# Query units of an attention stage reordered on TensorE, the first dense rows turned one unit earlier, and GpSimd's weight split started later

## The diff under test

In a query unit, TensorE now does transpose_phi for both groups of heads first, then project for two units ahead (only the first query unit keeps project in front), then transpose_raw, then numerators. ScalarE takes the exponentials of the next batch's first key unit behind the last query unit's evac_phi instead of ahead of it. In the last batch, three of the four steps of transpose_x move from the last query unit to the one before, with their evac_x on ScalarE, and the first of them on VectorE. GpSimd starts to load and split weights when the last key unit of the first batch has been summed; before, it started when the third key tile had arrived.

```diff
--- before.py
+++ after.py
@@ -322,7 +322,7 @@
                     pieces = [(src[c * P:(c + 1) * P, cols], hi[c][:, cols], lo[c][:, cols])
                               for src, hi, lo in ((w_gate, wg_hi, wg_lo), (w_val, wv_hi, wv_lo))
                               for c in range(KT) for cols in (slice(0, FF // 2), slice(FF // 2, FF))]
-                    pool.wait_ge(k_in[2], 16)
+                    pool.wait_ge(kv_done, NJ * 2)
                     for n, (src, hi, lo) in enumerate(pieces[:2]):
                         pool.dma_start(stage[:, n, :], src).then_inc(stage_in[n], 16)
                     for n, (src, hi, lo) in enumerate(pieces):
@@ -467,22 +467,28 @@
                                 project(b, u + 2)
                                 transpose_raw(b, u + 4)
                                 continue
-                            later(project, u + 2)
                             if u < NJ:
+                                later(project, u + 2)
                                 sum_kv(b, j)
                                 later(transpose_raw, u + 4)
                                 continue
-                            for g in range(groups(u) - 1):
+                            if u == NJ:
+                                later(project, u + 2)
+                            for g in range(groups(u)):
                                 transpose_phi(b, j, g)
+                            if u > NJ:
+                                later(project, u + 2)
                             later(transpose_raw, u + 4)
-                            transpose_phi(b, j, groups(u) - 1)
-                            if following is None and u == NU - 1:
+                            if following is None and u == NU - 2:
 
                                 pe.wait_ge(t_evac, B * NU)
                                 pe.wait_ge(sub_done, B * NU * 2)
+                                for k in range(KT - 1):
+                                    transpose_x(0, k)
+                            if following is None and u == NU - 1:
+
                                 pe.wait_ge(qt_evac, (B - 1) * NQT + TAIL * NG)
-                                for k in range(KT):
-                                    transpose_x(0, k)
+                                transpose_x(0, KT - 1)
                             numerators(b, j)
 
                     pe.wait_ge(idle_set, 1)
@@ -538,20 +544,24 @@
 
                         for u in range(NU):
                             j = u % NJ
-                            if (u + 1) % NU < NJ:
+                            if u + 1 < NJ:
                                 later(exps, u + 1)
                             if u == NJ - 1:
                                 keep_kv(b)
                             if u >= NJ:
                                 for g in range(groups(u)):
                                     evac_phi(b, j, g)
+                            if u == NU - 1:
+                                later(exps, NU)
                             later(evac_raw, u + 4)
                             if following is None and u == NJ:
                                 root_rows(nc, act, rows, 0)
+                            if following is None and u == NU - 2:
+                                act.wait_ge(small_in, 32)
+                                for k in range(KT - 1):
+                                    evac_x(0, k)
                         if following is None:
-                            act.wait_ge(small_in, 32)
-                            for k in range(KT):
-                                evac_x(0, k)
+                            evac_x(0, KT - 1)
 
                     for u in range(3):
                         evac_raw(0, u)
@@ -645,8 +655,10 @@
                                 square_rows(nc, dve, rows, 0, stage[:, 0, 0:DM])
                             if following is None and u == NJ + 1:
                                 scale_rows(nc, dve, rows, 0)
+                            if following is None and u == NU - 2:
+                                evac_x(0, 0)
                         if following is None:
-                            for k in range(KT):
+                            for k in range(1, KT):
                                 evac_x(0, k)
 
                     shift(0, 0)
```

## The computation

```python
# q, k, v: (4, 8, 576, 64); w_phi: (64, 128)
def phi(x):
    proj = x @ w_phi
    proj = proj - max(abs(proj), axis=-1)
    return concat(exp(proj), exp(-proj))
q_p, k_p = phi(q), phi(k)
kv = k_p.T @ v;  z = sum(k_p over the sequence)
x = (q_p @ kv) / (q_p . z + 1e-6)         # 2304 tokens x 512
# gated dense layer: w_gate, w_val 512x1536, w_out 1536x512
xn = x / sqrt(mean(x * x) + 1e-6) * rms_g
x = (silu(xn @ w_gate) * (xn @ w_val)) @ w_out
# experts: e = argmax(x @ router + bias[modality]); w1[e] 512x1024, w2[e] 1024x512
out = softmax(logits)[e] * (relu(x @ w1[e]) @ w2[e])
```

## The kernel as it stood

| | before |
|---|---|
| median of three runs | 908.71 us |
| the profiled execution's own time | 909.04 us |
| its span in the profile | 907.3 us |
| TensorE (PE) busy | 878.2 us, 97% |
| VectorE (DVE) busy | 455.1 us, 50% |
| ScalarE (ACT) busy | 325.3 us, 36% |
| GpSimd (POOL) busy | 126.0 us, 14% |
| last numerators of the attention start | at 182.22 us |
| first dense matmul starts | at 184.91 us |

### One profiled run, no edit

One profiled execution on the slowest core, in us unless ns is written; L12 is line 12 of the kernel. 1 busy time (PEld: TensorE's weight loads), 2 busy tenths in 40 slices (PEclk: granted clock), 3 DMA queues, 4 the chain that ended last, 5 costly groups with the idle time before them and its releaser, 6 DMA issues. The chain is left out here.

```text
span 907.3 us, 21376 instructions
## 1 busy us (share of the span) xinstructions
PE 878.2 (97%) x7524; PEld 781.8 (86%) x7525; DVE 455.1 (50%) x1123; ACT 325.3 (36%) x535; POOL 126.0 (14%) x168
## 2 busy tenths in 40 slices
PE   8979999899999999999999999999999999999997
PEld 6868888789999999999999999999878888888885
DVE  5656676743427345544742643564474524445521
ACT  4545646542331332222132122222443423435421
POOL 4782000000000100010010001001123112222122
PEclk9999999999999999999999999999999999999999
DMA  9986442133100200010020020000614414543311
GB/s 223 204 228 153 114 115 84 38 112 93 59 24 1 70 0 0 25 45 0 0 70 0 0 70 0 1 1 35 219 51 152 129 41 139 194 164 133 127 39 46
DMA packets 87404, 72.57 MB, mean 80 GB/s; under 512 B 66075, under 2 KB 66847, under 8 KB 87336
## 3 DMA queue, kind: packets, MB, share of 16 engines
q1 hardware_dynamic: 82120, 54.79, 21.3%
q0 software_dynamic: 5216, 16.84, 5.7%
HBM read 126.52 MB, written 14.82 MB: 156 GB/s over the span
## 5 line engine op out<-in xcount | busy, mean ns | idle before, releaser
L1328 ACT ACTIVATE silu<-psG 128x384 f32<-128x384 f32 x72 | 35.4, 492 | 259.5 <-PE psV L1096 259.5
L1475 DVE TENSOR_TENSOR hid<-psV,silu 128x384 f32<-128x384 f32 x72 | 40.0, 556 | 175.7 <-ACT silu L1328 175.7
L1096 PE MATMUL psG<-xT_hi,first_chunks 128*128 128x384 f32 x576 | 124.8, 338 | 1.5 <-DVE xT_lo L1468 1.5
L1096 PEld LDWEIGHTS psG<-xT_hi,first_chunks 128*128 128x128 f32 x576 | 103.0, 188 | 6.5 <-issue 1.7
L1096 PE MATMUL psV<-xT_hi,last_chunks 128*128 128x384 f32 x432 | 98.8, 337 | 0.0
L1112 PE MATMUL psO<-wo_hi,hT_hi 128*128 128x512 f32 x216 | 85.3, 395 | 0.0
L1112 PE MATMUL psO<-wo_hi,hT_lo 128*128 128x512 f32 x216 | 85.3, 395 | 0.0
L1112 PE MATMUL psO<-wo_lo,hT_hi 128*128 128x512 f32 x216 | 84.7, 392 | 0.0
L1096 PEld LDWEIGHTS psV<-xT_hi,last_chunks 128*128 128x128 f32 x432 | 77.9, 188 | 0.0
L1007 POOL DMA_INDIRECT token_list<-token_i,slot_i x18 | 17.6, 976 | 434.2 <-DVE slot_i L1527 430.6
L1477 DVE TENSOR_TENSOR hT_lo<-hid,hT_hi 128x384 fp32r<-128x384 f32 x72 | 40.2, 559 | 51.3 <-ACT hT_hi L1335 51.3
(11 more groups left out here) (250 smaller groups left out, 1679.7 us busy)
## 6 DMA issues: line engine op xcount, KB each, us to landing
raw_weights<-in_moe_w_dram SPq DMA_DIRECT2D x42, 2048.0 KB
routed_rows<-x SPq DMA_DIRECT2D x6, 774.0 KB, 4.5
row_tile<-attn_rows SPq DMA_DIRECT2D x6, 768.0 KB, 5.7
k_nat<-in_k_dram SPq DMA_DIRECT2D x16, 256.0 KB, 3.9
v_one<-in_v_dram SPq DMA_DIRECT2D x16, 256.0 KB, 6.0
q_nat<-in_q_dram SPq DMA_DIRECT2D x16, 256.0 KB, 3.7
attn_rows<-x_out SPq DMA_DIRECT2D x16, 256.0 KB, 2.2
stage<-in_moe_w_gate_dram POOLq DMA_DIRECT2D x8, 384.0 KB, 5.2
```

Of the source, the lines that this page charges most:

```text
L1096: mm = nc.tensor.matmul(bank[:, 0:BLK], w[k][:, f * P:(f + 1) * P], x[:, k, :], start=(n == 0), stop=(n == PARTS * KT - 1))
L1328: nc.scalar.activation(silu[:, f % 2, :], psG[f % 2][:, 0:BLK], ACT.Silu).then_inc(silu_done, 1)
L1475: nc.vector.tensor_tensor(hid[:, f % 2, :], psV[f % 2][:, 0:BLK], silu[:, f % 2, :], ALU.mult).then_inc(hid_done, 1)
```

## A guess before measuring

TensorE was taken to bound the attention stage, so only its short waits could be won: 8 + 5.4 + 1.2, or 14.6 us, less about 1 us of new waits, gave 13.6 us and 895 us, range 891 to 900.5 us.

## On the chip

Faster: a run takes 0.9% less time than it did.

The changed kernel takes 900.16 us (median of four runs, 898.84 to 900.93); the kernel before takes 908.81 us (median of four, 906.0 to 909.07). The ratio is 0.991, with a 95% interval of 0.9888 to 0.9933: 8.65 us faster, where 13.6 us had been summed up. The time lies 0.3 us inside the upper end of the stated range, 891 to 900.5 us, and 5 us over the 895 us that were predicted. The kernel before does not run evenly: in all 33 of its runs, those beside the experiments included, it took 903.99 to 910.99 us, four times under 905.

What follows compares the result with a forecast made beforehand.

Steps and rivals of the forecast that it cites:

- The wait for a store: Batch 0's division waiting for its row buffer to be stored: later weight loads save 3.9 us and 1.5 us of clock loss.
- The order of the units: Query units: project between the turning and numerators covers the waits for exponentials, saving 8 of 11.9 us.
- 1 us of new waits: Key sums waiting on exponentials that now come later: about 1 us taken off the sum.
- 1.2 us for the rows: Rows turned ahead: 1.2 us saved of the 1.5 us wait before the first dense matmul.
- the last unit with nothing left to fill it: Last query unit, with fewer x transposes to fill it: a new wait of about 1 us, an estimate.
- A usual unit: Numerators wait 0.39 us for exponentials in a usual query unit; project, 1.10 us, now covers that.
- The way to not faster: Moved weight loads hold up several stores of batches 0 and 1 by 3.9 us each; about 909 us; within 0.5% 0.05.

## Afterwards

### Why the direction was right and the size was not

**The main cause of the 8.65 us.** Two parts of the change add up. GpSimd's later start takes away a wait of 3.90 us for the store of a row buffer, and the slow matmuls behind it: put alone into the kernel before, it starts the first dense matmul 5.49 us sooner in the profile (184.91 to 179.42 us) and takes the time to 903.78 us, ratio 0.9953. The new order on TensorE, ScalarE and VectorE, with the rows turned a unit ahead, is the rest: 3.55 us on top of that (179.42 to 175.87; by the medians 903.78 to 900.16 us), and 3.35 us with the wait for the store still there (184.91 to 181.56, with GpSimd starting one key tile earlier than before). Which part is the larger is not settled: with the new order and GpSimd exactly as before, the median was 902.92 us, ratio 0.995 (0.9913 to 0.9987), as much as GpSimd's part alone. Three of these six runs took 900.3 to 901.0 us and three 904.8 to 906.2; the profile of a short one has 0.55 us of TensorE's wait for the store, and a long one was not profiled. With both parts every run took 898.84 to 900.93 us.

**The wait for a store, summed up as 5.4 us: right.** The prediction read a wait of 3.90 us for a division as a wait for the store of an output buffer, in a stretch where the DMA engines were 92% busy, with 1.5 us of slower matmuls behind it, and expected the later weight loads to remove both. They did: with GpSimd later and nothing else, no numerators (the products with kv) wait for a division. The store had been ready at 37.5 us and was issued at 45.35, behind loads of the next batch on the sync engine's queue. Of the 5.49 us, 0.96 were won already in the key units of batch 0, which the prediction did not have, and 4.5 in its query units. With the new order and GpSimd one key tile earlier than before, the wait was there again with 4.14 us, and twelve runs took 903.81 to 907.72 us. The Trainium skill, "DMA: Bandwidth & Descriptors", section "Issuing engines are not separate DMA queues", says that transfers started by the sync and the GpSimd engine run on the same DMA engines and interleave; the traces agree, as moving only GpSimd's loads, with the splits behind them, moved the sync engine's first store from 45.35 to 40.28 us.

**The order of the units, summed up as 8 us less 1 us of new waits, with 1.2 us for the rows: wrong, this is the step that failed.** These 8.2 us measured 3.4 to 3.6. The mechanism was right: project between the turning and numerators does cover a usual wait. The sum was not: by the list of waits the 8 us were 6.4 (11.9 to 5.5), the 1 us of new waits was 3.0, and a wait of 1.2 us had no term at all; the rows gave 1.5 instead of 1.2. Three things are in the difference, and a fourth is the cost told below.

- The new wait was mis-sized, and mis-placed. About 1 us of key sums waiting for exponentials was allowed. Key sums did not wait; project (the product with w_phi) did, 1.01 us at each of three changes of batch, 3.0 us in all. In the last query unit project now stands behind a transpose, 0.59 us later; the next project, at the head of the next key unit, has not moved. Between the two lies VectorE's work on the PSUM banks that project writes again: in batch 1 the largest values and the subtraction, 92.70 to 95.19 us, and TensorE starts at 95.33. The list put these waits down to ScalarE's copy, which ended at 95.25 us; with the copy made to end 1.5 us ahead of project the wait stayed 1.01 us, and with project put back in front in the last query unit it was gone. So the 1.27 us that numerators of the last query unit used to wait was exchanged for 1.01, and that unit got shorter by only 0.11 us in batch 1 (4.48 to 4.37 us). Putting project back in front there won no more than 0.18 us in batch 2, as numerators then waited 0.83 us: neither place gives the last unit the gain that was counted.
- The last batch was counted as if only project stood between the turning and numerators. Its waits for exponentials were 0.61 and three of 0.83 us before, 3.1 us; they are 0.61, 1.02, 1.11 and 0.94 us now, 3.7 us. The timelines of ScalarE and VectorE in the kernel after show what the 1.02 and the 1.11 us wait for:

```profile
157.93 1.28 ACT L707 ACT_TABLE_LOAD   x1
159.22 0.21 ACT L707 ACTIVATE ss<-ss 128x3 f32<-128x3 f32 x1
159.44 1.28 ACT L535 ACT_TABLE_LOAD   x1
160.74 0.60 ACT L535 ACTIVATE phiT<-psKV 128x512 f32<-128x512 f32 x1
...
165.17 0.59 ACT L536 ACTIVATE phiT<-psKV 128x512 f32<-128x512 f32 x1
```

```profile
166.04 0.69 DVE L632 TENSOR_TENSOR x_out<-psX,rden 128x512 f32<-128x512 f32 x1
```

  Two table loads of 1.28 us, for one square root of the rows, stand ahead of the exponentials of the second query unit. They stood there before too, under project and the first turning; with the turning moved forward they are in its way. The 1.11 us end with a division that VectorE finishes at 166.73 us, behind the scaling of the rows. The list names the exponentials, whose second group ended at 166.74 us; but by the program numerators may start once the first group and the division before theirs are done; the first group ended at 165.76 us, the division at 166.73, and they started at 166.78. Neither wait was tried alone. The 0.94 us are the last unit with nothing left to fill it, as predicted. What batch 3 won, 1.65 us, is about the wait ahead of the dense stage, 1.54 us, which is gone; a wait of project for VectorE of 0.56 us, which the prediction did not have, went too, and makes up for the 0.6 us that the waits of numerators grew by.
- A usual unit won 0.32 us and not its listed 0.39: the units of batch 1 that took 4.98 us take 4.66.

**A cost that was not foreseen.** In the changed kernel numerators of batch 0 stop for 1.17 us in the middle of their matmuls, at 40.2 us, with nothing that the profile shows to wait for; from their start at 38.00 us to the next row at 41.51 they take 3.51 us, where a usual unit's take 2.02. With GpSimd started 40 us later it was gone, and batch 0 got 1.5 us shorter (42.21 to 40.71 us); but batch 2, where the weight loads then lay, had two such waits, of 0.24 and 0.51 us, and got 1.4 us longer (40.57 to 41.97 us). The loads are not the whole cause: the wait was gone too with GpSimd starting a key tile earlier than before the change, and with GpSimd as in the changed kernel two runs, with ScalarE's copy or with project moved in the last query unit, had no listed wait there and others, of up to 1.18 and 1.31 us, in batch 1. Such waits stand at a few fixed instructions, behind the same 26 numerators in two kernels, and their length differs from run to run; what sets it stays open. That they are instruction fetches is an inference. The Trainium skill, "Runtime: NRT & Kernel Launch", section "Instruction fetch mechanics", says that each engine's sequencer fetches its next instructions by a DMA queue of its own, at a cost that is mostly hidden; fixed places fit the first half; 1.17 us, or 3.2 us in all with project put back in front in the last query unit, do not fit the second.

**The sum again, by the list of waits:** 3.9 us for the division and 1.5 us of clock, 6.4 us of exponentials (11.9 to 5.5) and 1.5 us ahead of the dense stage, less 3.0 us at project and 1.2 us with no engine named, are 9.1 us; the first dense matmul moved by 9.04. Smaller terms both ways are left out of this, the 0.96 us of the key units among them, so that the two agree so closely is luck in part.

**The way to not faster** was that the moved weight loads would hold up the stores of batches 0 and 1. In the changed kernel no division waits for a store at all.

### What to carry to other kernels

When an instruction is moved later on one engine, look for the next instruction that needs the buffer it fills or frees: moving project by 0.59 us in one unit, while its successor stayed put, brought 3.0 us of new waits against the 6.4 us of old ones that the order took away. A wait that ends on two engines within 0.1 us has two candidates; swap the order on one of them before believing the list. And one profile of a run whose times lie on two levels shows only one of the levels: here it would have given the whole gain to the order of the units, while the other runs gave much of it to GpSimd's later start.

### What the runs showed of the hardware

With GpSimd starting a key tile earlier than before, the granted clock fell to 0.50 (1.2 GHz) for 5 us behind a wait of TensorE of 4.14 us, and numerators of 2.09 us took 3.73: the wait cost about 1.6 us more than its own length in that group of matmuls alone. Issuing two loads on the sync engine's queue took 3.18 us at 40.04 us in the kernel before, and 4.71 us at 32.13 us in the changed one; a store at 42.77 us there took 0.36 us. The store of before stood behind such loads and was issued 7.9 us after its rows were ready: a store can be late before it has moved a byte. And a wait that no engine ends, behind the same 26 numerators, was 1.17, 0.30 or 0 us long.
